# Attention and two gated layers in one kernel: loading q ahead of v, taking two means later, and splitting the w_in blocks in another order

## The edit

SyncE loads q of pairs 3 and 5 ahead of the natural v of pairs 2 and 4, where it was the other way round. The means of pairs 2 and 4 are summed two steps later. Behind attention, each of the first three channel blocks has two w_in blocks split ahead of its values; before, two were split behind the values of blocks 0, 3 and 4. On GpSimd, x of pair 7 is split behind the second value, where it was behind the fourth w_in block.

```diff
         for c in range(B * C):
             if c + 1 < B * C:
                 between += [("gate", c + 1)]
+            if c + 1 < C:
+                between += [("win", 2 * c + 2), ("win", 2 * c + 3)]
             between += [("val", 2 * c), ("val", 2 * c + 1)]
             if 2 * c + 1 in FUSED_AFTER:
                 between += [("fused", FUSED_AFTER.index(2 * c + 1))]
-            between += [("win", n) for n in WINS_AFTER.get(c, ())]
...
-        means_at = [4, 9] + [T * p + 3 for p in range(2, PAIRS)]
+        means_at = [4, 9] + [T * p + (5 if p in LATE_MEANS else 3) for p in range(2, PAIRS)]
...
             for p in range(PAIRS):
-                if 0 < p < PAIRS - 1:
+                if 0 < p < PAIRS - 1 and p + 1 not in LATE_MEANS:
                     load_v_nat(p + 1)
                 if p + 2 < PAIRS:
                     load_heads(p + 2, q_h, q_nat, q_loaded, q_turned)
+                if p + 1 in LATE_MEANS:
+                    load_v_nat(p + 1)
...
-                if kind == "win" and n in (1, 3):
-                    split_x(PAIRS - 2 + n // 2)
+                if kind == "win" and n == 1:
+                    split_x(PAIRS - 2)
                 if kind == "val":
                     c, w = channels(n)
                     split(g_hi[:, c, w], g_lo(c)[:, w], work[:, n % 3, 0:HALF], g_hi_ready, n + 1, g_split)
+                if kind == "val" and n == 1:
+                    split_x(PAIRS - 1)
...
-WINS_AFTER = {0: (2, 3), 3: (4, 5), 4: (6, 7)}
+LATE_MEANS = (2, 4)
```

## What the kernel has to compute

```python
# q, k, v: (2, 8, 768, 64); block 32, window 16
k_sum = k.reshape(B, H, nb, block, D).max(axis=3)
v_sum = v.reshape(B, H, nb, block, D).mean(axis=3)
scores_l = scale * np.matmul(q, k.transpose(0, 1, 3, 2))      # kept where |i - j| < 16
scores_s = scale * np.einsum('bhsd,bhnd->bhsn', q, k_sum) + np.log(block)
a = softmax(concat([masked scores_l, scores_s]))              # + 1e-9 in the sum
x = a @ concat([v, v_sum])                                    # then (B, S, H * D)

# first gated layer
gate = sigmoid(causal depthwise convolution of x with conv_w, 5 taps)
x = (gate * (x @ w_val)) @ w_out

# second gated layer
u, v = split(relu(x @ w_in))
v_s = w_spatial @ layernorm(v) + b_spatial
out = (u * v_s) @ w_out2
```

## Baseline

| what | before |
|---|---|
| median of 3 runs | 287.51 us (287.47 to 287.81) |
| the profiled execution's own time | 287.47 us |
| its span in the profile | 285.8 us |
| TensorE (PE) busy | 276.9 us, 97% |
| VectorE (DVE) busy | 219.4 us, 77% |
| ScalarE (ACT) busy | 175.1 us, 61% |
| GpSimd (POOL) busy | 93.2 us, 33% |
| DMA | 25.55 MB in 52283 packets, 88 GB/s of HBM traffic over the span |

### Its profile

The page is one execution under the profiler, slowest core; times in us unless marked ns, Lnnn a source line. Parts: engine busy times, 40 slices in busy tenths (PEclk is TensorE's granted clock), DMA queues, the critical chain, the costliest instruction groups (busy, mean ns, idle before and its releaser), DMA issues.

```text
span 285.8 us, 5930 instructions
## 1 busy us (share of the span) xinstructions
PE 276.9 (97%) x2013; PEld 256.0 (90%) x2013; DVE 219.4 (77%) x597; ACT 175.1 (61%) x479; POOL 93.2 (33%) x112
## 2 busy tenths in 40 slices
PE   7989999998999999999999999999999999999996
PEld 5778988997889999998999888998899999999996
DVE  5799998999599999951130966995659899798942
ACT  3799988999878468542475355543455453644632
POOL 6535676477877958740000000000016000000000
PEclk9999999999999999999999999999999999999999
DMA  6999999999712302400230000000040000001424
GB/s 155 234 226 192 202 231 186 219 262 239 211 38 85 121 0 62 142 0 0 68 101 0 2 1 0 2 0 0 0 149 0 0 2 0 1 3 55 147 76 165
DMA packets 52283, 25.55 MB, mean 89 GB/s; under 512 B 44426, under 2 KB 48030, under 8 KB 52254
## 3 DMA queue, kind: packets, MB, share of 16 engines
q1 hardware_dynamic: 51438, 24.99, 37.2%
q10 hardware_dynamic: 816, 0.20, 0.3%
HBM read 22.03 MB, written 3.15 MB: 88 GB/s over the span
## 4 chain that ended last, share of the span: by engine, by line
PE 80%; SPq 10%; DMA 6%; DVE 2%; issue 1%; DVEq 0%
PE psum L906 69%; DMA q_nat<-in_q_dram 4%; SPq L547 3%; PE psum L847 3%; PE psum L819 2%; SPq L563 2%; DMA raw_out<-in_moe_w_out_dram 2%; SPq L559 2%; PE psum L830 2%; PE psum L989 1%; PE psum L861 1%; PE psum L787 1%; SPq L569 1%; PE psum L872 1%; SPq L588 1%
## 5 line engine op out<-in xcount | busy, mean ns | idle before, releaser
L1092 ACT ACTIVATE probs<-neg_s,neg_max 128x120 f32<-128x120 f32 x96 | 36.8, 386 | 2.6 <-DVE neg_max L1379 2.2
L722 POOL TENSOR_TENSOR vn_lo<-vn_all,vn_hi 128x768 fp32r<-128x768 f32 x3 | 5.8, 1956 | 83.7 <-ACT vn_hi L1221 83.7
L819 PE MATMUL psum<-k_win,qT 128*128 128x120 f32 x192 | 30.7, 285 | 0.6 <-DVE neg_max L1379 0.4
L1379 DVE CUSTOM_DVE_ANT_0 neg_s<-psum,mask 128x120 f32<-128x120 f32 x96 | 24.4, 276 | 6.1 <-PE psum L819 5.7
L819 PEld LDWEIGHTS psum<-k_win,qT 128*128 128x128 f32 x192 | 24.9, 191 | 2.3 <-ACT qT L1076 0.6
L1449 DVE SCALAR_TENSOR_TENSOR psum<-xT,conv_c,psum 128x384 f32<-128x384 f32 x48 | 25.9, 615 | 0.2 <-ACT psum L1130 0.2
L722 POOL TENSOR_TENSOR g_lo<-work,g_hi 128x384 fp32r<-128x384 f32 x16 | 16.0, 1019 | 10.3 <-ACT g_hi L1190 10.3
L1092 ACT ACTIVATION_READ_ACCUMULATOR probs<-neg_s,neg_max 128x1 f32 x96 | 18.2, 190 | 0.0
L847 PEld LDWEIGHTS psum<-probsT,v_win 120*64 120x64 f32 x384 | 13.2, 137 | 4.5 <-issue 4.5
L847 PE MATMUL psum<-probsT,v_win 120*64 120x64 f32 x384 | 16.4, 228 | 0.2 <-issue 0.2
L1264 ACT ACTIVATE u<-psum 128x384 f32<-128x384 f32 x16 | 7.8, 488 | 13.9 <-PE psum L906 13.7
(11 more groups left out here) (183 smaller groups left out, 817.0 us busy)
## 6 DMA issues: line engine op xcount, KB each, us to landing
v_win<-in_v_dram SPq DMA_DIRECT2D x16, 240.0 KB, 5.3
v_nat<-in_v_dram SPq DMA_DIRECT2D x8, 384.0 KB, 4.3
k_nat<-in_k_dram SPq DMA_DIRECT2D x14, 192.0 KB, 4.3
q_nat<-in_q_dram SPq DMA_DIRECT2D x14, 192.0 KB, 4.6
raw<-in_moe_w_spatial_dram SPq DMA_DIRECT2D x6, 384.0 KB, 3.3
raw<-in_moe_w_in_dram SPq DMA_DIRECT2D x8, 256.0 KB, 3.3
out_dram<-rows SPq DMA_DIRECT2D x12, 128.0 KB, 1.8
out_dram<-rows SPq DMA_DIRECT2D x6, 256.0 KB, 2.0
```

The source lines that it names most:

```text
L722: nc.gpsimd.tensor_tensor(dst_lo, src, dst_hi.bitcast(F32), ALU.subtract).then_inc(lo_sem, 1)
L819: ins = nc.tensor.matmul(bank_s(i)[:, g, :], qT[:, s, 2 * t + g, :], k_win[:, s, 2 * t + g, :], start=True, stop=True)
L1092: ins = nc.scalar.activation(probs[:, i % RING, g, :], neg_s[:, i % 3, g, :], ACT.Exp, bias=neg_max[:, i % 4, g:g + 1], scale=-1.0, accum_ ...
L1379: nc.vector.tensor_tensor_reduce(out=neg_s[:, i % 3, g, :], in0=bank_s(i)[:, g, :], in1=mask[:, e, :], scale=-(float(D) ** -0.5), scalar=B ...
```

## A guess before measuring

TensorE, busy for 97% of the span, was taken as the bound. Before 70.8 us, -0.9 + 2 x 0.9 = +0.9 us, within the w_out block's 1.3 us slack, leaving nothing: 287.4 us, between 286.8 and 288.0 us.

## Timing with the edit

Slower: a run takes 0.61% more time than it did.

| what | after |
|---|---|
| median of 17 runs | 289.11 us (288.69 to 290.03); before, beside it: 287.51 us (286.06 to 289.25), 17 runs |
| ratio to before | 1.0061, 95% interval 1.0045 to 1.0078 |
| the profiled execution's own time | 289.04 us |
| its span | 287.3 us |
| TensorE / VectorE / ScalarE / GpSimd busy | 276.8 / 219.4 / 174.9 / 92.9 us |

The kernel is 0.6% slower, about 1.8 us by the ratio. No engine does more work; TensorE's busy time is the same to 0.1 us, so the time is all waiting. One of the later runs of the kernel before (290.17 us, at a granted clock of 0.994) was in a slower state and is left out of the ratios; all the others count.

The account below looks back on a forecast made before the run.

Parts of the forecast that it names:

- The order of the w_in blocks costs nothing: Behind attention: x of pair 7 stays at about 100 us, needed near 101.6 us, margin 1.6 us, so TensorE never waits.
- GpSimd's work on the w_in blocks moves ahead of the gated values: On GpSimd: splitting the w_in blocks comes before its work on the gated values; no cost was given.
- The waits for q go away: TensorE's two waits for q loads, 0.9 us together: loading q ahead of v should take away most of that.
- The late means stall TensorE by 0.9 us in each of two pairs: In pairs 2 and 4: means 2.6 us later against 1.6 us slack, so stalls of about 0.9 us each.
- The w_out block lands at 70.8 us whatever is done, and its 1.3 us wait takes the stalls up: First w_out block: DMA over 90% busy, bytes unchanged, so landing stays; its 1.3 us slack exceeds the +0.9 us sum.
- The strongest way to a slower kernel: Late-means stalls of 1.5 us each and w_out landing later too, so 0.8 us or so gets through: 288.3 us.

## Looking back

### Why the prediction of no change was wrong

The prediction was 287.4 us, between 286.8 and 288.0 us: the stalls of the late means were to vanish in a wait for the first w_out block, and the new order of the w_in blocks was to cost nothing. The kernel took 289.11 us, about 1.8 us more than before.

The main cause. The new order of the w_in blocks costs about 1.3 us of the 1.8 us when it is made alone (ratio 1.0045, 1.0015 to 1.0076). Behind attention VectorE makes 16 gated values, counted from 0, and GpSimd the low part of each. GpSimd now splits two w_in blocks (2.56 us) ahead of the low part of value 2, which ends at 103.7 us and not at 101.0 us. The values go round three buffers, so VectorE may not write value 5 before that: it waits 1.94 us, and 0.55 us at value 3. In the kernel before, VectorE was busy for 35.88 of the 36 us from 86 to 122 us (one wait, 0.2 us), so the 2.5 us stay in its queue, and its low part of the first fused weights starts at 113.64 us and not at 110.94 us. That low part is the last to read the bank of PSUM (where TensorE puts its sums) that the third fused product writes. In the kernel before, TensorE came to that product at 112.96 us, when the bank had been free since 111.6 us; the slack was 1.3 us, and 2.5 less 1.3 is the 1.2 us that TensorE lost: the product starts 1.42 us later, 0.22 us of it from attention. (The trace lists 0.81 us as the wait for `wu_lo`; TensorE came there 0.2 us later by small delays at the values before it.) Two runs show it from both sides. With the new order alone and a fourth buffer, the loss was gone (ratio 0.9999, 0.9968 to 1.0029). With nothing changed but 2.56 us of needless work put ahead of that same low part, the kernel before got 1.0054 times slower (1.0024 to 1.0085).

The second cause. Summing the means of pairs 2 and 4 two steps later costs as well: made alone, 1.0031 (1.0010 to 1.0053), about 0.9 us; together with the new load order 1.0035 (1.0009 to 1.0061). That it costs is shown by these times; where the time is lost isn't. In the profiled executions TensorE starts on the products with w_val at 78.61 to 78.92 us in the three kernels with late means and at 78.14 to 78.81 us in the five without (78.69 us in the kernel before), so no pair of traces shows 0.9 us. The load order alone gave 1.0010 (0.9989 to 1.0031). The two parts of the change sum to 0.80% where both together measured 0.61%; the intervals are too wide to say whether anything is shared.

The steps of the prediction:

- *The order of the w_in blocks costs nothing: "TensorE never waited here and still shouldn't".* This is the step that failed; it cost about 1.3 us. The prediction looked only at what TensorE needs directly, the low part of x of pair 7, and found 1.6 us of margin. That was right as far as it went: its making still started at 98.4 us, and the margin was larger still, for the first products with low parts in that value began at 103.22 us in the kernel before. But in the same stretch VectorE was as full as TensorE, and only its share over the whole span (77%) hid that. A wait of a full engine isn't made up for; it travels until some slack ends it, and the slack, 1.3 us, was smaller than the wait. Nothing in the prediction asked what VectorE waits for.
- *GpSimd's work on the w_in blocks moves ahead of the gated values.* The prediction said so and put no price on it. GpSimd was busy for only 33% of the span before, but idle time elsewhere doesn't help a piece of work that stands behind another in its queue: 2.56 us ahead of one low part made VectorE wait 1.94 us.
- *The waits for q go away.* They did, with the whole change, and also with the late means alone, where q is still loaded behind v; with the load order alone 0.2 of the 0.9 us were left. So the new load order isn't shown to be what removed them.
- *The late means stall TensorE by 0.9 us in each of two pairs.* The mechanism was right, the size too small: 1.6 us each with loads and means together, and 1.0 and 1.6 us in the whole change. With loads and means together the copy into place began 3.0 us later (32.05 to 35.01 us) and not 2.6 us: the means themselves were summed only 2.27 us later (28.84 to 31.11 us), but ScalarE took them out of PSUM at 34.61 us and not at 31.65 us, 2.96 us later. And TensorE came to the product that needs it a little earlier, at 35.0 us (36.58 less 1.58) and not at 35.15 us.
- *The w_out block lands at 70.8 us whatever is done, and its 1.3 us wait takes the stalls up.* In the profiled executions that nearly held: the transpose started at 70.80 us before, at 71.03 us with the whole change and at 70.85 us with loads and late means alone. By the times of all runs it didn't. The landing isn't fixed: with the loads of the kernel before, but the new split order, the transpose started at 70.07 us with a wait of 0.39 us, in the kernel with the needless work at 69.94 us without any (there a later w_out block was waited for by 0.63 us, and the products with w_val started at 78.69 us, as in the kernel before), and with four buffers at 70.74 us without any, since TensorE had waited 2.4 us for q ahead of it. So the slack at this block was 1.3 us in one execution and less in others, while the stalls are there in every trace with late means. The times fit that: with the late means, alone or with the load order, none of 24 runs was under 287.3 us; of the kernel before, 25 of 35 and 10 of 23 runs beside them were. That the w_out landing is what varied between those runs, and so lets the stalls through, is inferred from the few that were profiled and not shown; the runs that were only timed have no trace.

The strongest way to a slower kernel that the prediction named (stalls of 1.5 us each and part of it through, 288.3 us) was half of what happened. The other half, VectorE's waits, had no line in it.

The Trainium skill, in "Perfetto Trace Analysis", "Optimization Strategy", says that the most-contended engine can change from one stretch of a kernel to the next, and that a repeated gap on the engine that should be full can mean too few buffers. The trace agrees in part: VectorE is full from 86 to 122 us at 77% over the span, but TensorE is full there too (36.00 of 36 us), so here a second engine fills up and the first stays full; and a fourth buffer took VectorE's gaps away, though these were two single waits, of 0.55 and 1.94 us, and not one that repeats. It also says, in "GPSIMD Engine Reference", "Engine selection", that GpSimd takes about twice VectorE's time for elementwise work with two inputs. Here a 128x512 difference took GpSimd 1.28 us, while VectorE's 0.68 us for the same shape had one input in PSUM, so the comparison is near but not the same.

### What to carry to other kernels

Read the busy share of every engine in the stretch that a change touches, not over the span: where a second engine is full too, ask what it waits for, and compare its new wait with the slack of the next thing that it hands to the bounding engine. When work is moved ahead in an engine's queue, look at what stands behind it there, and at how many buffers the producer of that work has before it must stop. A wait for a DMA that one profile shows isn't a fixed reserve: take it as a range, and don't set fixed stalls against it one for one.

### What was not expected of the hardware

The landing of one load moved by 0.9 us or more between kernels that issue the same loads in the same order up to it. TensorE's first w_out transpose started at 70.80 us after a wait of 1.27 us in the kernel before, at 70.07 us after 0.39 us with only a later stage changed, and at 69.94 us after none with only needless work added in a later stage. SyncE issued that load at 64.80, 64.70 and 65.06 us in these three, so it isn't a matter of when it was issued. In the kernel before, the DMA engines were over 90% busy up to there in all slices from 7 us on. Why the landing moves stays open. Without the one run of 290.17 us, the kernel before varied by 4.2 us over 34 runs on one chip (285.25 to 289.46 us), and the kernel with loads and late means by 1.8 us over 12 (287.3 to 289.11 us). Of the 34, 25 were under 287.3 us and 7 over 288.0 us; of the 12, none and 4: with the stalls of the means the times under 287.3 us are gone; whether the longest times grew, 12 runs don't tell.
